# Two activation tiles of each group kept in PSUM, remainders split between two engines, weight sums moved to a third, in a gated recurrence followed by two feed-forward layers

**Trace summary.** One profiled execution on the slowest core, in us unless ns is written; L12 is line 12 of the kernel. 1 busy time (PEld: TensorE's weight loads), 2 busy tenths in 40 slices (PEclk: granted clock), 3 DMA queues, 4 the chain that ended last, 5 costly groups with the idle time before them and its releaser, 6 DMA issues.

```text
span 1082.1 us, 14230 instructions
## 1 busy us (share of the span) xinstructions
PE 1026.8 (95%) x4392; PEld 824.0 (76%) x4392; DVE 832.0 (77%) x1001; ACT 728.8 (67%) x1334; POOL 727.6 (67%) x521
## 2 busy tenths in 40 slices
PE   3999898889899999999999999999999999999998
PEld 3877676767778878888878788877788887887886
DVE  6766766999848989778979777888866677767775
ACT  6655665656656768777657767767766666777665
POOL 2875794676756777745886854885954686677454
PEclk9999999999999999999999999999999999999999
DMA  6554536434453121352212152222222321322320
GB/s 230 176 203 164 180 137 219 165 135 150 144 199 122 69 102 70 103 180 105 103 69 102 69 180 108 102 80 91 71 101 94 116 103 68 103 74 98 114 96 39
DMA packets 53036, 130.76 MB, mean 121 GB/s; under 512 B 5984, under 2 KB 16736, under 8 KB 51936
## 3 DMA queue, kind: packets, MB, share of 16 engines
q1 hardware_dynamic: 52960, 129.85, 34.1%
HBM read 106.82 MB, written 23.00 MB: 120 GB/s over the span
## 4 chain that ended last, share of the span: by engine, by line
PE 38%; POOL 28%; issue 21%; DVE 6%; DMA 4%; ACT 2%; SPq 1%; POOLq 0%; ACTq 0%; DVEq 0%
POOL g_lo L1307 23%; PE chain L437 10%; PE acc L478 7%; PE acc L479 7%; PE acc L475 6%; PE pair L437 5%; PE single L437 3%; DMA zout<-w_in_dram 2%; POOL xin1lo L1283 2%; DVE g_act L1113 1%; POOL zout L1299 1%; DMA zraw<-w_out_dram 1%; POOL xin0hi L1263 1%; DVE hid L1094 1%; POOL xin0lo L1283 1%
## 5 line engine op out<-in xcount | busy, mean ns | idle before, releaser
L1307 POOL TENSOR_TENSOR g_lo<-g_act,g_hi 128x512 fp32r<-128x512 f32 (+1 forms) x384 | 536.1, 1400 | 310.5 <-ACT g_hi L756 309.6
L756 ACT ACTIVATE g_hi<-g_act 128x512 fp32r<-128x512 f32 (+1 forms) x384 | 238.6, 621 | 65.0 <-DVE g_act L1113 35.3
L714 ACT ACTIVATE snap<-chain 128x512 f32<-128x512 f32 (+1 forms) x240 | 141.5, 590 | 143.6 <-PE chain L437 124.9
L1094 DVE TENSOR_TENSOR hid<-pair,snap 128x512 f32<-128x512 f32 (+1 forms) x160 | 108.0, 675 | 109.8 <-PE pair L437 101.7
L437 PE MATMUL chain<-xin1hi,w_main 128*128 128x512 f32 (+1 forms) x416 | 163.7, 398 | 13.0 <-ACT snap L714 9.1
L478 PE MATMUL acc<-g_lo,w_down0hi 128*128 128x512 f32 (+1 forms) x384 | 152.2, 396 | 5.1 <-POOL g_lo L1307 5.0
L478 PE MATMUL acc<-g_lo,w_down1hi 128*128 128x512 f32 (+1 forms) x384 | 151.0, 393 | 3.2 <-POOL g_lo L1307 3.2
L1113 DVE SCALAR_TENSOR_TENSOR g_act<-g_act,hid 128x512 f32<-128x512 f32 (+1 forms) x120 | 153.3, 1286 | 0.3 <-ACT g_act L742 0.2
L475 PE MATMUL acc<-g_hi,w_down0hi 128*128 128x512 f32 (+1 forms) x384 | 150.9, 393 | 2.7 <-ACT g_hi L756 1.8
L475 PE MATMUL acc<-g_hi,w_down1hi 128*128 128x512 f32 (+1 forms) x384 | 151.1, 393 | 2.5 <-ACT g_hi L756 1.8
L479 PE MATMUL acc<-g_hi,w_down0lo 128*128 128x512 f32 (+1 forms) x384 | 150.6, 392 | 0.0
(11 more groups left out here) (103 smaller groups left out, 1941.0 us busy)
## 6 DMA issues: line engine op xcount, KB each, us to landing
w_main<-sums_kept SPq DMA_DIRECT2D x80, 512.0 KB, 3.7
w_main<-blocks_kept SPq DMA_DIRECT2D x80, 256.0 KB, 3.1
w_a<-blocks_kept SPq DMA_DIRECT2D x80, 128.0 KB, 3.9
zout<-w_in_dram SPq DMA_DIRECT2D x32, 256.0 KB, 3.6
blocks_kept<-w_main SPq DMA_DIRECT2D x16, 512.0 KB, 3.1
w_main<-blocks_kept SPq DMA_DIRECT2D x16, 512.0 KB, 4.5
sums_kept<-xin0hi SPq DMA_DIRECT2D x16, 512.0 KB, 3.0
out_dram<-zout SPq DMA_DIRECT2D x10, 512.0 KB, 5.1
```

What stands on the lines that cost most here:

```text
L714: act.activation(snap[k][:, 0:n], chain[g % 2][:, 0:n], ACT.Copy).then_inc(s_snap, 1)
L756: act.activation(g_hi[h % 4][:, 0:n], g_act[h % 4][:, 0:n], ACT.Copy).then_inc(s_ghi, 1)
L1094: dve.tensor_tensor(hid[i][:, 0:n], bank[:, 0:n], snap[(0, 2, 1)[k]][:, 0:n], ALU.add).then_inc(s_evac, 1)
L1307: pool.tensor_tensor(g_lo[h % 4][:, 0:n], g_act[h % 4][:, 0:n], g_hi[h % 4][:, 0:n].bitcast(F32), ALU.subtract).then_inc(s_glo, 1)
```

**Timings so far.**

- time, median of 3 runs: 1086.24 us (1085.78 to 1086.68)
- profiled execution, its own time: 1083.92 us
- span of the profiled execution: 1082.1 us
- TensorE matmuls busy: 1026.8 us, 95% (4392 instructions)
- VectorE busy: 832.0 us, 77% (1001)
- ScalarE busy: 728.8 us, 67% (1334)
- GpSimd busy: 727.6 us, 67% (521)
- DMA: 130.76 MB, 121 GB/s mean
- granted TensorE clock, mean: 0.992

**Computes.**

```python
sig = 1.0 / (1.0 + np.exp(-f_logit))
f = lower_bound[None, None, :] + (1.0 - lower_bound[None, None, :]) * sig
i = 1.0 - f
for t in range(S):
    h = f[:, t] * h + i[:, t] * x[:, t]
    y[:, t] = h
...
h = x @ w_in                                  # first layer
g = h * (1.0 / (1.0 + np.exp(-1.702 * h)))
x = g @ w_out
...
h = x @ w_in                                  # second layer
g = np.where(h >= 1, h, np.where(h <= -1, 0.0, (h + 1) ** 2 / 4))
return g @ w_out
```

**Change tried.** In block stages C11 is now summed in place in the PSUM bank `single` and read from there, as C12 already was from its chain bank, so two of a group's four hidden tiles never go to SBUF before the activation. For C12 (and in plain stages for C11 and C12) the result of step g is written back into PSUM, and VectorE, not GpSimd, makes the remainder g_lo; GpSimd keeps the rest. The four weight sums of a job move from VectorE to GpSimd, in place, with two raw buffers instead of one, and the jobs are spread otherwise: in stages 1, 3, 4 and 5, with the rounding and the store some steps after. Loads and input splits are issued at other places, and the steps before the first stage are reordered. Arithmetic and matmul count stay the same. The matmuls of a bank now wait for VectorE's remainder (`bank_free`) where g was written into the bank.

```diff
@@ -41,7 +41,7 @@
-A11, A12, S1, S2, S3, S4 = range(6)
+A11, A12, S2, S4, S3, S1 = range(6)
 B11, B21, B22, T1, T3, T2, T4 = range(7)
...
@@ -155,12 +155,27 @@
 SUMS_AT = {}
 for _g in range(4):
-    SUMS_AT[1, 2 * _g + 1] = (0, _g)
-    SUMS_AT[3, _g] = (0, 4 + _g)
-    SUMS_AT[3, 4 + _g] = (1, _g)
-    SUMS_AT[4, 2 * _g] = (1, 4 + _g)
+    SUMS_AT[1, 4 * _g + 1] = _g
+    SUMS_AT[4, 4 * _g + 1] = NG + 2 + _g
+for _g in range(6):
+    SUMS_AT[3, _g] = 4 + _g
+for _g in range(2):
+    SUMS_AT[5, _g] = 2 * NG - 2 + _g
+def by_dve(h):
+    return h % 4 == C12 or h % 4 == C11 and is_plain(stage_of(h))
+KEPT_AFTER = {True: 2, False: 1}
+LO_BEFORE = [0]
+for _h in range(TILES_BEFORE[NS]):
+    LO_BEFORE.append(LO_BEFORE[-1] + by_dve(_h))
 def build(nc, x, f_logit, lower_bound, w_in0, w_out0, w_in1, w_out1, out):
...
@@ -191,7 +206,7 @@
         zraw = sbuf("zraw", [P, 4 * 512], F32)
         zout = sbuf("zout", [P, 4 * 512], F32)
-        hid = {i: sbuf(f"hid{i}", [P, 512], F32) for i in (C11, C22, C21)}
+        hid = {i: sbuf(f"hid{i}", [P, 512], F32) for i in (C22, C21)}
         snap = [sbuf(f"snap{k}", [P, 512], F32) for k in range(3)]
...
@@ -206,7 +221,7 @@
         raw_up = [zout[:, r * 512:(r + 1) * 512] for r in range(2)]
         raw_down = [zraw[:, 1024 + r * 512:1024 + (r + 1) * 512] for r in range(2)]
-        raw_sums, new_sums = zout[:, 1536:2048], zout[:, 1024:1536]
+        raw_sums = [zout[:, 1024 + r * 512:1024 + (r + 1) * 512] for r in range(2)]
         made_sums = [xin[0][0][:, 2 + 2 * r:4 + 2 * r, :].rearrange("p a b -> p (a b)") for r in range(2)]
...
@@ -248,7 +263,25 @@
                 return ring[i][:, 0:width(si)]
             g = (h - TILES_BEFORE[si]) // 4
-            return (chain[g % 2] if i == C12 else hid[i])[:, 0:width(si)]
+            return (single if i == C11 else chain[g % 2] if i == C12 else hid[i])[:, 0:width(si)]
+        def activated(h):
+            return hidden_of(h) if by_dve(h) else g_act[h % 4][:, 0:width(stage_of(h))]
+        def remainder_done(eng, h):
+            if by_dve(h):
+                eng.wait_ge(s_glo_dve, LO_BEFORE[h + 1])
+            else:
+                eng.wait_ge(s_glo_pool, h + 1 - LO_BEFORE[h + 1])
+        def buffer_free(eng, h):
+            if h >= 4:
+                if by_dve(h - 4):
+                    eng.wait_ge(s_g, h - 3)
+                else:
+                    remainder_done(eng, h - 4)
         def source_of(si):
...
@@ -322,19 +355,20 @@
                     sp.wait_ge(s_down_pool if by_pool else s_down_dve, count)
                 sp.dma_start(raw_down[g % 2], down_source[l][g]).then_inc(s_raw_down[g % 2], 16)
-            def load_raw_sums(l, g):
-                if (l, g) > (0, 0):
-                    sp.wait_ge(s_wsum, 4 * (made_n(l, g) - 1))
-                sp.dma_start(raw_sums, up_source[l][g]).then_inc(s_raw_sums, 16)
+            def load_raw_sums(job):
+                l, g = divmod(job, NG)
+                if job >= 2:
+                    sp.wait_ge(s_sums, job - 1)
+                sp.dma_start(raw_sums[job % 2], up_source[l][g]).then_inc(s_raw_sums[job % 2], 16)
             def keep_blocks(l, g):
                 sp.wait_ge(s_blocks, made_n(l, g))
                 sp.dma_start(blocks[NG * l + g], w_main[g % 2][:, 0:4].rearrange("p a b f -> p (a b f)").bitcast(F32))\
                   .then_inc(s_kept_blocks[g], 16)
-            def keep_sums(l, g):
-                sp.wait_ge(s_sums, made_n(l, g))
-                sp.dma_start(sums[NG * l + g], made_sums[g % 2].bitcast(F32)).then_inc(s_kept_sums[g], 16)
+            def keep_sums(job):
+                sp.wait_ge(s_sums, job + 1)
+                sp.dma_start(sums[job], made_sums[job % 2].bitcast(F32)).then_inc(s_kept_sums[job % NG], 16)
             def slot_free(G):
...
@@ -377,11 +411,14 @@
             def first(a):
                 return a[0:BASE[1]].rearrange("(p k j) -> p k j", p=P, k=K)
-            for h in range(2):
+            def load_half(h):
                 sp.dma_start(gate[:, 0:1024].rearrange("p (k j) -> p k j", k=K)[:, :, h * 256:(h + 1) * 256],
                              first(f_logit)[:, :, h * 256:(h + 1) * 256]).then_inc(s_gate_early[h], 16)
+            load_half(0)
             sp.dma_start(lb[:], lower_bound).then_inc(s_lb, 16)
             load_raw_up(0, 0)
+            load_half(1)
             sp.dma_start(state[:, 0:1024], x[0:BASE[1]].rearrange("(p m) -> p m", p=P)).then_inc(s_x_early[0], 16)
...
@@ -399,27 +436,30 @@
                     if g == 7:
                         load_third(1)
+                    if g >= 6:
+                        load_raw_down(1, g - 6)
                 if si == 1:
-                    if g == 0:
-                        load_raw_sums(0, 0)
-                        load_raw_down(1, 0)
-                        load_raw_down(1, 1)
+                    if g in (2, 4, 6):
+                        load_raw_down(1, g // 2 + 1)
                     if g == 4:
                         load_raw_up(1, 0)
                         load_raw_up(1, 1)
-                    if g == 2 or g == 6:
-                        load_raw_down(1, g // 4 + 2)
                 if si == 2:
                     keep_blocks(1, g)
                     if g + 2 < NG:
                         load_raw_up(1, g + 2)
-                    if g < 4:
-                        load_raw_down(1, g + 4)
-                if (si, g) in SUMS_AT:
-                    job = NG * SUMS_AT[si, g][0] + SUMS_AT[si, g][1]
-                    keep_sums(*divmod(job, NG))
-                    if job + 1 < 2 * NG:
-                        load_raw_sums(*divmod(job + 1, NG))
+                    if g < 3:
+                        load_raw_down(1, g + 5)
+                for step in (2 * g, 2 * g + 1) if is_plain(si) else (g,):
+                    if (si, step - KEPT_AFTER[is_plain(si)]) in SUMS_AT:
+                        job = SUMS_AT[si, step - KEPT_AFTER[is_plain(si)]]
+                        keep_sums(job)
+                        if job + 2 < 2 * NG:
+                            load_raw_sums(job + 2)
+                if (si, g) == (0, 7):
+                    load_raw_sums(0)
+                    load_raw_sums(1)
                 if G + 2 < GROUPS and not is_made(G + 2):
...
@@ -489,6 +529,13 @@
                 elif si > 5:
                     pe.wait_ge(s_z[d], evac_n(si - 1, 1 - t))
+            def bank_free(h):
+                if by_dve(h):
+                    remainder_done(pe, h)
+                else:
+                    pe.wait_ge(s_g, h + 1)
             def weights_ready(G):
...
@@ -561,9 +608,9 @@
                     input_ready(si)
                 if after_plain and g < 2:
-                    pe.wait_ge(s_g, TILES_BEFORE[si] - 2 + g)
-                else:
-                    pe.wait_ge(s_g, h0 - 8 + C12 + 1)
+                    bank_free(TILES_BEFORE[si] - 3 + g)
+                else:
+                    bank_free(h0 - 8 + C12)
                 product(si, g, A11, B11, c, True).then_inc(s_chain, 1)
...
@@ -574,15 +621,14 @@
                 product(si, g, S2, T2, c, False).then_inc(s_chain, 1)
                 half_unit(second, 0)
-                if S > 0 and not (after_plain and g == 0):
-                    pe.wait_ge(s_evac, third_n(S - 1, 0))
+                bank_free(h0 - 4 + C11)
                 product(si, g, A12, B21, single, True).then_inc(s_single, 1)
                 half_unit(second, 1)
                 pe.wait_ge(s_snap, third_n(S, 1))
                 product(si, g, S1, T1, c, False).then_inc(s_chain, 1)
                 half_unit(third, 0)
                 if after_plain and g == 0:
-                    pe.wait_ge(s_g, TILES_BEFORE[si])
+                    bank_free(h0 - 1)
                 else:
...
@@ -689,14 +735,12 @@
                 act.activation(w_down[l][0][:, 2 * g:2 * g + 2, :], raw_down[g % 2].rearrange("p (s d) -> p s d", s=2),
                                ACT.Copy).then_inc(s_down_hi, 1)
-            def sums_hi(l, g):
-                act.wait_ge(s_wsum, 4 * made_n(l, g))
-                if g >= 2:
-                    act.wait_ge(s_kept_sums[g - 2], 16 * (l + 1))
-                elif l == 1:
-                    act.wait_ge(s_kept_sums[NG - 2 + g], 16)
-                act.activation(made_sums[g % 2].rearrange("p (a b f) -> p a b f", a=4, b=2)[:, :, 0, :],
-                               new_sums.rearrange("p (a f) -> p a f", a=4), ACT.Copy).then_inc(s_sums_hi, 1)
+            def sums_hi(job):
+                act.wait_ge(s_wsum, 4 * job + 4)
+                if job >= 2:
+                    act.wait_ge(s_kept_sums[(job - 2) % NG], 16 * ((job - 2) // NG + 1))
+                act.activation(made_sums[job % 2].rearrange("p (a b f) -> p a b f", a=4, b=2)[:, :, 0, :],
+                               raw_sums[job % 2].rearrange("p (a f) -> p a f", a=4), ACT.Copy).then_inc(s_sums_hi, 1)
             def z_evac(si, order):
...
@@ -753,7 +795,7 @@
                 if h >= 4:
```

(130 more changed lines are left out.)

33 lines of the change are left out of this document (16 added, 17 removed).

**Outcome.** Faster: a run takes 3.7% less time than it did.

The kernel after takes 1043.86 us (median, 1043.34 to 1046.1) against 1086.01 us (1081.28 to 1086.68) for the kernel before; the ratio of the mean times is 0.9625, 95% interval 0.9594 to 0.9655. It is 42 us faster; 13 us were forecast. The profiled executions span 1082.1 and 1044.3 us, 37.8 us apart. That of after, with a time of 1046.1 us and a mean granted clock of 0.992, is the slowest of four; the others took 1043.3 to 1043.9 us at 0.997 to 0.998.

What follows compares the result with a forecast made beforehand. TensorE was taken as the bound, with only its gaps to win: 8 us in stages 3 and 4, 3 in stages 1 and 2, 1 later, 0.5 each at start and tail, 13 off 1086.2: 1073 us, range 1064 to 1082.

Steps and rivals of the forecast that it cites:

- What bounds the kernel: Whole kernel: TensorE, matmuls busy 1026.8 of 1082.1 us; only its 55 us of gaps, said to lie early, can go.
- About 8 us in stages 3 and 4: Stages 3 and 4: about 8 of the 11.1 us that TensorE waited there would go.
- VectorE's relief from the weight sums: VectorE loses the four weight sums, put at 2.6 us a job, 21 us in stage 3.
- VectorE's new remainder and C11's cheaper step g cancel: On VectorE: C11's step g falls from 1.31 to 0.68 us; one new remainder a group adds 0.68 us.
- 3 us in stages 1 and 2, where remainders arrive sooner: Stages 1 and 2: 3 us saved because remainders arrive sooner.
- 1 us later in the run: Later in the run: 1 us saved, where GpSimd and snap waits add up to a few us.
- 0.5 us each from the start and the tail: Start and tail of the run: 0.5 us saved at each.
- The way to the other side: C12 remainder, late in VectorE's order, holds TensorE 0.2 us more than saved in 80 groups: 1089 us; slower 0.07.

**Why the prediction was wrong.**

The direction was right; the size, 13 us forecast and 42 us measured (1086.0 to 1043.9 us), was not. What failed is the sum: it gave 3 us to stages 1 and 2, where 11.7 were measured, 8 us to stages 3 and 4 (16.7), 1 us to the rest of the run (12.7 in stages 6 to 12, less a loss of 4.1 in stage 5), and no term to two placements, the loads of the second layer's raw down weights and the splits of the next stage's input into a rounded part and a remainder.

The outcome has one description: TensorE, which bounds the kernel, waits less. Between its first matmul and the tail its idle time fell from 36 to 12 us, and in seven of the eight stages from stage 6 on it now runs without a gap, at 83.5 us for 360 matmuls started every 232 ns (79.3 us in the stage of 480 tokens). It has several causes, and undoing each by itself in the kernel after gives its price: the loads of the second layer's raw down weights (with the steps of their rounding) at their old places 14.1 us, the remainders back on GpSimd 12.5 us, the weight sums back on VectorE 9.8 us, the input splits at the old groups 6.6 us, C11 back in SBUF 5.7 us. With all five undone the kernel takes 1087.8 us, the kernel before to 2 us. Each price is a difference of medians of four executions, whose mean granted clock differs (0.992 to 0.998 in the kernel after) and their times with it, so it is good to some 3 us.

**What bounds the kernel: right.** TensorE does, and only its gaps could go. Of the 55.3 us idle, 15.2 are the wait for the first input and some 4 the tail, which leaves 36 us; the sum credited 12 of them (and 1 to start and tail), and 24 went. The gaps did not all lie early, as was said: 10.3 us of them stood behind 380 us. The room was also larger than the idle time. A matmul lasts 0.39 us in the trace while they start every 0.232 us, so a start that is late by 0.16 us or less shows as no idle time, and every longer gap shows 0.16 us short: TensorE's busy time fell by 14.0 us (1026.8 to 1012.8) with the same 4392 matmuls. By the spacing of the starts some 11 of the 14 us are such hidden lateness and some 3 us are matmuls that ran at half clock (an estimate). The Trainium skill, Perfetto Trace Analysis, section Identifying the Most-Contended Engine, says that the matmul busy share is not a good measure of how close a kernel is to its bound, because pipelined matmuls look smaller in the trace. The 14 us agree with the first; the reason differs here, where a matmul's record is longer than the spacing of the starts (0.39 against 0.232 us).

**"About 8 us in stages 3 and 4": mis-sized, measured 16.7.** VectorE was the full engine there (92.7 of 100 us), as read; stage 3 fell from 96.4 to 83.4 us and stage 4 from 51.5 to 47.8. The price of VectorE's relief from the weight sums was right (2.57 us a job in the kernel before, 2.6 forecast); what it does to TensorE was taken too small. The weight sums carry 7.3 us of stage 3, the remainders 4.0.

**"VectorE's new remainder and C11's cheaper step g cancel": nearly right in itself, and it left out the larger effect.** The new remainder took 0.684 us and C11's step g fell to 0.677 us, as priced (from 1.36 us in the first layer, 1.06 us in the second). But step g on C22 and C21, which the change does not edit, fell from 1.29 and 1.14 us to 0.92 and 0.80 us, about 45 us of VectorE's time (64 x 0.37 + 64 x 0.34). The cause is GpSimd: with the remainders back there, and nothing else, these steps take 1.28 and 1.21 us. In the kernel before, a step g with both operands in SBUF takes 0.67 us where no GpSimd instruction runs beside it (42 of them) and 1.31 us on average where one does (198); with one operand in PSUM it takes 0.68 us either way. The Trainium skill, SBUF — State Buffer, section Who interferes with whom, states this rule: a VectorE instruction with two SBUF inputs contends with a GpSimd instruction that reads SBUF, one with at most one SBUF input doesn't (outside modes that use both of VectorE's ports). The trace agrees. So each remainder that left GpSimd shortened both engines' queues.

**"3 us in stages 1 and 2, where remainders arrive sooner": wrong cause, measured 11.7.** The main cause was on another engine. ScalarE stood 15.1 us, in four waits, behind the loads of the raw down weights, and the activations behind these roundings in its program came late: VectorE waited up to 6.1 us for one of the first layer. This placement of loads was in the diff and was given no term. By itself, put into the kernel before, it brings 7.7 us (1077.9 us), and VectorE's longest such wait is 1.3 us. Taken from the kernel after, it costs 14.1 us, 12.0 of them in stages 1 and 2. That is more than it brings alone, for stage 1 then takes 53.8 us against 49.4 in the kernel before; why, and how the gain divides between the loads and the later steps of the rounding, no run shows. The remainders, which the forecast named, carry 3.8 us of stages 1 and 2.

**"1 us later in the run": wrong, measured 12.7 us in stages 6 to 12.** These gaps were read as small waits for GpSimd and for snap copies (ScalarE's copies of partial sums out of PSUM). 7.8 us more stood in a row named "issue", all of it behind 390 us, and got no term. They are the wait of a stage's first matmul for the last remainder of its input on GpSimd, which in all five places ended 0.10 or 0.11 us before that matmul. The change makes these splits a group earlier. With the earlier splits the gaps stay away even if remainders and C11 are undone; with the old splits they are 0.4 to 0.6 us under the new load of GpSimd and VectorE and 0.8 to 1.9 us under the old one. Three parts cover for each other here: in stages 6 to 12 the remainders put back alone cost nothing, C11 1.8 us and the splits 3.2 us, all three together 11.3 us. The other 1.4 us are about what a piece of half clock cost the profiled execution of the kernel before in stage 7 (87.9 us, and 86.4 in runs without it).

**"0.5 us each from the start and the tail": near nothing.** The first matmul starts 0.7 us later and stage 13 is 0.5 us longer. Stage 0 is 2.1 us shorter, most of it clock: the kernel before had 3.4 us at half clock there, and variants of the kernel after with such a piece take 45.4 us in stage 0 against 43.7 without.

**The way to the other side did not open.** The C12 remainder's late place in VectorE's order held TensorE for 0.5 us in two places over the whole run. The price given for it was also summed wrongly: 0.2 us more than is saved in each of 80 groups would be 1102 us, not 1089, which has the forecast saving in it as well.

**A loss that was not foreseen.** Stage 5 grew by 4.1 us: TensorE waited 4.6 us for a snap copy that stood behind an exponential waiting for its 1 MB gate load, and the clock was granted at 1.2 of 2.4 GHz for 6.8 us from within that wait on. The other three executions of the kernel after, at a mean granted clock of 0.997 to 0.998, can have had at most some 6 us at half in all (0.003 of 1042 us, twice, an estimate), against 16 in this one, so part of the 4.1 us belongs to the profiled execution. With that load issued a group earlier stage 5 takes 83.5 us. With two more loads moved the kernel takes 1033.0 us, and the granted clock is 1.000 over the run.

**What to carry to other kernels.**

Price each placement that a diff moves (a load, a split, a step in an engine's program) against the waits that now end on it, on every engine and not only on the bounding one; here moving a few loads was worth 7.7 us alone and 14.1 us in company, as much as any move of work from one engine to another. Where VectorE has steps with two SBUF operands and GpSimd works beside it, moving an instruction off GpSimd speeds up VectorE steps that are not edited. A row named "issue" may be a wait too: look at what ended just before. When a kernel is bound by pipelined matmuls, count starts (number times spacing) against the stage's length; the idle rows alone understate what can be won. Undoing parts one at a time misstates what they do together: the five prices add up to 48.7 us where all five undone cost 44.0, and in stages 6 to 12 three of them add up to 5.0 us where together they cost 11.3.

**What the runs showed of the hardware.**

- A VectorE step with two SBUF operands on 128x512 or 128x480 took 0.67 us alone and 1.31 us on average (up to 1.83 us) beside a GpSimd instruction; with one operand in PSUM 0.68 us in both cases.
- Four 128x128 sums on GpSimd took 0.49 to 0.59 us each, 2.1 us a job, where VectorE had taken 0.29 to 0.99 us each, 2.6 us a job; the estimate ahead was at most some 6 us.
- A 1 MB load took 8.0 us from issue to landing at 283 us, with another 1 MB load and weight loads beside it. In another place a 128 KB load held TensorE for 4.6 us, and for 0.6 us once a 1 MB load beside it had been moved.
- The granted clock was at half for two pieces of 3.4 us and one of 6.8 us during or just after TensorE's waits, 13.6 us in all inside the kernel after, and at no time between start-up and end in the kernel whose waits were at most 1.3 us. In the kernel before it was at half for five pieces of 3.4 us behind waits of 1.3 to 2.7 us, and not behind one of 1.9 us at 731 us.
